# Unread products of two constant matrices in the waits of both routings of an attention and two-layer MoE kernel

## What was changed

PE is given products `earlier` x `ones` into bank 2 of PSUM, which nothing reads, ahead of three of its waits in each layer: 5, 12 and 34 of them in layer 0, and 15, 20 and 17 in layer 1. No semaphore is added or moved.

```diff
+            def stay_busy(count):
+
+                for _ in range(count):
+                    m.matmul(psum[:, 2, 0:P], earlier[:, :], ones[:, :], start=True, stop=True)
+
...
+                stay_busy((5, 15)[layer])
                 pe.wait_ge(hot_ready, layer + 1)
                 m.matmul(psum[:, 6, 0:T * E], earlier[:, :], flat(onehot, T), start=True, stop=False)
                 m.matmul(psum[:, 6, 0:T * E], ones[:, :], flat(so_far, T), start=False, stop=True)
                 m.matmul(psum[:, 7, 0:E], ones[:, :], by_expert(so_far, T)[:, :, T - 1], start=True,
                          stop=True).then_inc(ranked, 1)
 
+                stay_busy((12, 20)[layer])
                 pe.wait_ge(pairs_ready, 2 * layer + 2)
                 for t in range(T):
                     pe.wait_ge(row_ready, (0, TOK_TILES)[layer] + t + 1)
...
+                stay_busy((34, 17)[layer])
                 transpose_in(0)
                 up(0, 0, 2 + E * layer)
                 pe.wait_ge(gates_ready, layer + 1)
```

## The program it belongs to

```python
# x: attention output (pooled + banded), N=2304 tokens of D=512; E=8 experts, F=1024
def _moe_ref(x, w_gate, w_output_gate, w1, w2):
    logits = x @ w_gate
    e_idx = np.argmax(logits, axis=1)
    ...
    for e in range(E):
        mask = e_idx == e
        h = np.maximum(x[mask] @ w1[e], 0.0)
        ye = h @ w2[e]
        out[mask] = gate_w[mask, None] * eom[mask, e, None] * ye
def _moe2_ref(x, w_gate, w1, w2):   # the same, without the output gate
    ...
def reference(**kwargs):
    attn_out = _attn_ref(**attn_kwargs)
    x = ...                          # (4, 8, 576, 64) -> (2304, 512)
    x = _moe_ref(x=x, **moe_kwargs)
    return _moe2_ref(x=x, **moe2_kwargs)
```

## The kernel as it stood

| what | value |
|---|---|
| median of 3 runs | 848.57 us |
| the profiled execution's own time | 845.02 us |
| its span | 842.9 us |
| PE busy | 733.7 us, 87% of the span |
| DVE busy | 500.7 us, 59% |
| mean granted TensorE clock | 0.931 |
| routing of layer 0: PE's waits before L1144, L1153, L1175 | 2.7, 4.5, 8.8 us |
| routing of layer 1: the same waits | 3.9, 5.1, 4.6 us |

### Profiler output for the unedited kernel

The page is one execution under the profiler, slowest core; times in us unless marked ns, Lnnn a source line. Parts: engine busy times, 40 slices in busy tenths (PEclk is TensorE's granted clock), DMA queues, the critical chain, the costliest instruction groups (busy, mean ns, idle before and its releaser), DMA issues.

```text
span 842.9 us, 16042 instructions
## 1 busy us (share of the span) xinstructions
PE 733.7 (87%) x4833; PEld 597.5 (71%) x4834; DVE 500.7 (59%) x984; ACT 348.9 (41%) x466; POOL 179.8 (21%) x203
## 2 busy tenths in 40 slices
PE   4679788882899999999989995499999999999993
PEld 3558677772688777877767874368888888888872
DVE  6667766627766878778797866841334542464210
ACT  3355555423334453544544435012344543465211
POOL 1465574411011111111111110001211121111111
PEclk9889999965699999999999998579999999999998
DMA  9979422382671654435455430331344641652110
GB/s 174 192 160 218 122 79 80 97 315 93 207 279 37 196 178 137 159 127 189 185 191 182 137 138 25 124 114 38 115 169 137 225 143 46 226 181 101 37 37 16
DMA packets 101284, 118.13 MB, mean 140 GB/s; under 512 B 63231, under 2 KB 67839, under 8 KB 101120
## 3 DMA queue, kind: packets, MB, share of 16 engines
q1 hardware_dynamic: 90256, 88.22, 36.0%
q0 software_dynamic: 7200, 22.55, 7.5%
q10 hardware_dynamic: 3792, 6.87, 2.2%
HBM read 100.58 MB, written 18.09 MB: 141 GB/s over the span
## 4 chain that ended last, share of the span: by engine, by line
PE 42%; DVE 13%; issue 10%; ACT 4%; DVEq 3%; ACTq 2%; DMA 1%; POOLq 0%
PE psum L1190 18%; PE psum L1213 17%; DVE psum L942 4%; DVE w_lo L780 4%; ACT w_hi L592 3%; PE psum L1200 3%; DVE l_now L942 2%; ACTq L626 1%; PE psum L1175 1%; DVE x_lo L925 1%; PE psum L1228 1%; DVEq L951 1%; DMA x_in<-x_rows,src_list 1%; DVE hid_lo L931 1%; PE psum L1153 0%
## 5 line engine op out<-in xcount | busy, mean ns | idle before, releaser
L780 DVE TENSOR_TENSOR w_lo<-staged,w_hi 128x1024 f32 (+1 forms) x128 | 148.1, 1219 | 38.4 <-ACT w_hi L592 37.4
L1213 PE MATMUL psum<-w_hi,hid_hi 128*128 128x512 f32 x352 | 142.3, 404 | 7.6 <-DVE hid_lo L931 6.4
L1213 PE MATMUL psum<-w_hi,hid_lo 128*128 128x512 f32 x352 | 138.4, 393 | 0.0
L1213 PE MATMUL psum<-w_lo,hid_hi 128*128 128x512 f32 x352 | 137.7, 391 | 0.0
L1190 PE MATMUL psum<-w_hi,x_hi 128*128 128x512 f32 x352 | 117.8, 417 | 17.5 <-DVE x_lo L925 17.0
L931 DVE TENSOR_TENSOR hid_lo<-psum,hid_hi 128x1024 fp32r<-128x1024 f32 x44 | 53.9, 1225 | 129.7 <-ACT hid_hi L637 127.5
L592 ACT ACTIVATE w_hi<-staged 128x1024 f32 (+1 forms) x128 | 124.6, 1049 | 10.4 <-issue 10.4
L637 ACT ACTIVATE hid_hi<-psum 128x1024 fp32r<-128x1024 f32 x44 | 45.1, 1026 | 193.5 <-PE psum L1200 193.5
L1190 PE MATMUL psum<-w_lo,x_hi 128*128 128x512 f32 x352 | 113.1, 403 | 0.0
L942 DVE CUSTOM_DVE_ANT_0 psum<-y_sb,wg 128x512 f32<-128x512 f32 x168 | 110.6, 720 | 4.1 <-issue 4.1
L1190 PE MATMUL psum<-w_hi,x_lo 128*128 128x512 f32 x352 | 112.7, 402 | 0.0
(11 more groups left out here) (178 smaller groups left out, 915.5 us busy)
## 6 DMA issues: line engine op xcount, KB each, us to landing
staged<-in_moe_w SPq DMA_DIRECT2D x128, 512.0 KB, 5.2
y_rows<-y_sb POOLq DMA_DIRECT2D x22, 256.0 KB, 2.3
v<-in_v SPq DMA_DIRECT2D x8, 576.0 KB
x_rows<-x_out ACTq DMA_DIRECT2D x18, 256.0 KB, 2.7
q_raw<-in_q SPq DMA_DIRECT2D x16, 256.0 KB, 5.1
k_raw<-in_k SPq DMA_DIRECT2D x16, 256.0 KB, 5.0
v_win<-in_v SPq DMA_DIRECT2D x28, 140.0 KB
wg<-in_w_gate_t ACTq DMA_DIRECT2D x1, 2048.0 KB, 8.7
```

What stands on the lines that cost most here:

```text
L780: w.tensor_tensor(w_lo[:, at], staged[:, c * PIECE:(c + 1) * PIECE], w_hi[:, at].bitcast(F32), ALU.subtract).then_inc(lo_done[half], 1)
L1213: ins = m.matmul(psum[:, 5, :], x[:, i, :], wt[:, o:o + DM], start=(i == 0 and x is hid_hi and wt is w_hi), stop=(i == KF - 1 and x is hid ...
```

## Measured

Change in run time: -0.48%.

The changed kernel takes 843.7 us, the median of 20 runs (838.0 to 850.98), against 848.03 us for the kernel before (20 runs, 839.96 to 854.24). The ratio is 0.9952 with a 95% interval of 0.9931 to 0.9973 (it leaves out executions in the slow state; the two medians alone give 0.9949): 4.3 us faster, clear of noise but small. The profiled execution took 840.69 us with a span of 838.5 us and a mean granted clock of 0.951, where it was 0.931 before. PE's busy time rose from 733.7 to 759.5 us; the fillers are in that number.

A forecast was written before the change was run, and what follows sets the result against it. PE waits for DVE or the gather, then runs the first `up` at half clock. Best-case gain about 2.3 plus 4, some 6 us, about half kept, 3 us: 845.3 us, range 841.0 to 850.0.

The forecast's parts named there:

- within 0.5%: Whole kernel: time within 0.5% of before, chance 0.57; faster by over 0.5% had 0.33, slower by over 0.5% 0.10.
- 24 records at 0.20 us: First `up` of each layer: 24 records of 0.43 less 0.23 us in its slow half, about 2.5 us saved.
- this short gap: Between the turning of the rows and the first `up`, while x is split: the clock may fall; no size given.
- DVE's split of w2 in layer 0: Layer 0: DVE's own work on w2's low part ends at 222.6, so no more than about 2.1 us comes through.
- 2.3 for the layer: Layer 0's share of the best-case sum, about 2.3 plus 4, some 6 us.
- a quicker ranking in layer 1: Layer 1's routing: ranking with the clock up saves about 1 us.
- DVE's one-hot rows: Listing products: short and sparse, paced by DVE, so the clock may fall during them.
- The price of a filler: One filler product: 0.27 us at full clock, 0.43 to 0.47 at half; 34 fillers about 9 us against 8.8 of wait.
- the clock had fallen around the listing: Listing: the clock may fall, so fillers behind start at half speed and run 0.5 to 2.5 us late per layer.
- About half of the gain will be left: Whole kernel: of some 6 us at best, 3 us expected to remain.
- The late fillers: Fillers behind the listing in each layer: start at half speed and run 0.5 to 2.5 us late.
- The strongest way to the other side: Filler groups start at half clock; the 34, 15 and 17 push the path back 2 to 3 us each: 853 us.

## Afterwards

### Why the prediction was right, and what it sized wrongly

I forecast 845.3 us with a range of 841 to 850 and gave "within 0.5%" the larger chance, 0.57, against 0.33 for more. The kernel went from 848.03 to 843.7 us, ratio 0.9952 (0.9931 to 0.9973): 0.48% faster. The interval reaches to both sides of 0.5%, so which of the two cases came true isn't settled.

**The main cause: the first `up` of each layer runs at full clock.** The `up` is the first product of a layer with w1, right behind the wait for the gathered rows. Before the change, its 24 matmuls of 512 columns took 7.98 us in layer 0 and 8.03 us in layer 1: the clock was at 0.50 (1.2 GHz) from the listing on, through the 8.8 and 4.6 us of waiting for the gather, and for the first half of the `up`. With the change they took 5.69 and 5.67 us at 1.00 (2.4 GHz), 2.3 us less in each layer. With only the 34 and 17 products ahead of the gather's wait the kernel was at 0.9951 of before, as fast as with all six groups; with only the four earlier groups it was at 1.0008 and the `up` cold. The eight profiles agree. A stage is the time from DVE's first reduction of a routing to the third turning of gathered rows:

| kernel | first `up`, layer 0 | stage | first `up`, layer 1 | stage |
|---|---|---|---|---|
| before | 7.98 | 44.96 | 8.03 | 46.12 |
| the change | 5.69 | 40.37 | 5.67 | 43.29 |
| the change, second profile | 5.68 | 43.85 | 5.69 | 44.69 |
| only 34 and 17, ahead of the gather's wait | 5.67 | 43.53 | 7.23 | 45.46 |
| only the 34 in layer 0 | 5.69 | 43.60 | 7.89 | 45.89 |
| only the earlier groups | 8.49 | 45.83 | 8.02 | 46.05 |
| about half as many everywhere | 8.12 | 44.78 | 7.14 | 44.66 |
| the same, with 8 columns | 7.78 | 45.15 | 8.03 | 46.17 |

In layer 0 each stage with a warm first `up` (5.7 us) is shorter than each with a cold one (7.8 us or more). The forecast had named this `up` and had put 2.5 us on it, from half-clock and full-clock rows of the profile before. Its working says 24 records at 0.20 us, which would be 4.8 us; the slow half has 12 records, and these give the 2.4 that it used.

The Trainium skill, "TensorE: Matmul & The Clock Gate", section "Part 1: The HAM clock gate (the "warmup" mystery)", says that a monitor sets TensorE's clock to one of two levels by how busy it has been. The traces here agree on the two levels, 0.50 and 1.00. They add that being occupied was not enough. Products of 8 columns with the same weight loads kept PE recorded as busy for 7.79 of 7.80 us, the clock stayed at 0.50, and the time at 1.0005 of before. The same number of 128-column products lifted it.

**The clock must be held to the end of the wait.** With about half the number of 128-column products, PE was idle for the last 3.4 us of the gather's wait. The clock fell before the `up`, which took 8.1 us, and the kernel took 0.9995 of before (0.9955 to 1.0035). The 34 products of the change, ending at most 0.6 us before the rows were turned, left only the 1.5 us in which ACT and DVE split the rows, and in four profiled executions with 34 products the first `up` of layer 0 took 5.7 us each time. The forecast had feared this short gap; at 1.5 us it did no harm in layer 0. At 2.3 us, in layer 1 of the kernel with only the last groups, the clock did fall inside the `up`, which took 7.2 us. The length of the gap alone doesn't decide it: behind waits of 1.9 to 2.0 us for split rows, in layer 0, some `up`s kept full clock and others lost it.

**A limit that held: DVE's split of w2 in layer 0.** The forecast said that no more than about 2.1 us would come through, because DVE had work on w2's low part to do before it could split the next rows (its sum then has 2.3 for the layer). In the profile of the change DVE went from this work to the gates without a gap, and the second `up` began 2.7 us earlier in its stage than before: 0.5 us from a quicker turning of the rows, and the rest about what the limit let through. In the three other profiles with 34 products it began only 1.2 to 1.7 us earlier, since the first rows were turned 0.8 to 1.4 us later in the stage than before.

**A term left out: the second `up` of layer 0.** The forecast counted only the first one. In the profiled execution of the change the second also ran wholly at full clock, in 5.7 us against 7.6. The rise had come before it, not within it, and that is 1.9 us of the 4.6 us gained in layer 0. It isn't certain to be there: in the two kernels that had fillers only ahead of the gather's wait the second `up` took 7.4 us.

**A term that paid nothing: the ranking.** I had put 1 us on a quicker ranking in layer 1. It was 1.0 us quicker, but the 15 products ahead of it took 5.2 us against a wait of 3.9 us, because the clock fell while they ran (0.66 from 520 to 525 us), and the ranking began 1.0 us late. In a second profile they took 6.4 us and it began 2.2 us late, which left the routing 1.3 us behind. The kernel with only the earlier groups had the listing at 10.37 us behind DVE's first reduction, against 10.32 before: gain and price cancel. The listing itself gained nothing at full clock (2.9 us in both), as DVE's one-hot rows set its pace, which the forecast had said.

**The price of a filler was too high, and the 34 took the time forecast for another reason.** I had priced them at 0.27 us each at full clock, 9 us in all, from products of 8 columns. They cost 0.235 us, so that 34 would take 8.0. They took 9.3 us, since the clock had fallen around the listing, as the forecast feared, and they began at half clock; they ended about 1.1 us behind the gather. That the sum came out is luck.

**"About half of the gain will be left" was somewhat low, and had only part of the reasons.** The forecast kept 3 of 6 us; the medians differ by 4.3. Against the one profile before, the stages of the two profiles of the change are shorter by 7.4 and 2.5 us together. The late fillers were one loss, as forecast. Another was not foreseen: in the second profile PE stood 2.3 us for the third tile's rows, whose gather took 10.2 us, and behind that wait the clock fell once more, for nine w2 matmuls. The stage of layer 0 then gained 1.1 us, not 4.6. With the 34 products of layer 0 alone the same stage gained 1.4 us, with a wait of 0.4 us for the same gather. The long gather isn't an effect of the early PE: in eight profiles it took 3.4 to 5.8 us in three and 9.2 to 10.2 us in five, and one of the five is the kernel with only the earlier groups, whose `up` was cold and whose PE didn't wait. Why it is long stays open, and how large the average loss is wasn't measured.

**The stages differ from execution to execution.** With the same kernel layer 0's stage took 40.4 and 43.9 us, layer 1's 43.3 and 44.7, and the part before the routings, which no kernel here touches, differed by up to 4.6 us between the eight profiles. The rises and falls of the clock lay at other places of the kernel each time. The same section of the Trainium skill says that the monitor's window runs freely and doesn't restart with a kernel, so that the point of the rise varies from run to run. No run here shows the monitor itself, but the moving points of rise and fall agree with it. The times of one kernel spread over 10 to 12 us, and they go with the mean granted clock: in 32 runs of the kernel before, from 840.1 us at 0.933 to 851.4 us at 0.913, the correlation is -0.80. Which of the two causes the other isn't shown. With such a spread a gain of 4 us needed 20 runs.

**The strongest way to the other side,** cold fillers that push the path back by 2 to 3 us in three places, happened once in that size, ahead of layer 1's ranking (2.2 us). Its return was larger than I had allowed for in that case, since the first `up` was warm nonetheless, and the kernel wasn't slower.

### What to carry to other kernels

Filler products pay where a wait at which TensorE would cool stands right ahead of dense products on the critical path. Put them last in the wait, with as many columns as those that worked here (128; those of 8 did nothing), and in a number that reaches its end. The earlier groups alone gave nothing here (1.0008); whether they add something to the last ones isn't settled. Count fillers at the full-clock price only if the clock is known to be up when they start, for at half clock they overrun the wait. And look at what comes next: in one of the two profiles of the change TensorE, having arrived 1.7 us earlier at the second `up`, then stood 2.3 us for the next gather. Judge a gain of this size by many runs and not by a pair of profiles, which here said 7.4 us in one case and 2.5 in the other.

### What the runs showed of the hardware that was not expected

- A PE recorded as busy all the time can sit at half clock: 36 records of 8-column f32 products in 7.83 us, and PE busy for 7.79 of 7.80 us, clock 0.50. Fillers of 128 columns in the same number had 0.73 on average, and 1.00 behind them.
- Twenty f32 products of 128x128 by 128 columns took 4.7 us at full clock, 0.235 us each. At half clock 5 of them took 2.4 us, 0.48 us each. The estimate in the forecast from products of other widths was 0.27 and 0.43 to 0.47.
- The indirect gather of the first tile's rows took 6.4 to 8.3 us in layer 0 of the eight profiles. That of the third tile's rows took 3.4 to 5.8 us in three of them and 9.2 to 10.2 us in five. With 5.8 us DMA moved 344 GB/s beside it, with 10.2 us 360 GB/s.
